# Moving one sine and its gating product within a step, and cutting the products by tile

### Which function is being tuned?

```python
scores = scale * np.matmul(q, k.transpose(0, 1, 3, 2))      # 4 batches, 8 heads, 576 x 576
kth = np.partition(scores, -32, axis=-1)[..., -32:-31]
scores = np.where(scores >= kth, scores, -1e9)
attn = softmax(scores); x = attn @ v                        # x becomes 2304 x 512
h = x @ w_in                                                # 2304 x 2048
g = h * np.cos(h)
x = g @ w_out                                               # 2304 x 512
...                                                         # top-1 mixture of 8 experts
```

### What was edited?

In step i = 5 the sine of groups 8 to 11 (`sine(m, 1, 0)`) moves on ScalarE from behind `copy_probs` to behind the exponentials, ahead of `below`. On GpSimd the gating product is no longer cut into pieces of two groups by 256 tokens, but of four groups by one tile of 128 tokens, tile 0 first. The first piece of i = 5 moves ahead of the masks; the others, and all of i = 3, stay behind `normalise`. TensorE's waits in `outputs` follow the new cut. The number of instructions stays the same.

```diff
@@ -399,28 +399,30 @@
                     nc.gpsimd.tensor_scalar(EX[:, u % 3, i * S:(i + 1) * S], EX[:, u % 3, i * S:(i + 1) * S], RD[:, u % 2, i:i + 1], 1.0,
                                             ALU.mult, ALU.mult).then_inc(s["probs_ready"], 1)
 
-            def gate(st, piece):
-
-                for m, i in block_at(st):
-                    if i in (3, 5):
-                        g = (i - 3) // 2
-                        f = g * 8 + piece * 2
-                        pool.wait_ge(s["cos_done"], m * 8 + 4 * g + 2 + piece // 2 + 1)
-                        nc.gpsimd.tensor_tensor(HS[:, f:f + 2, :], HS[:, f:f + 2, :], R[:, g, piece * 2:piece * 2 + 2, :],
-                                                ALU.mult).then_inc(s["gated_done"], 1)
+            def gate(st, i, piece):
+
+                for m in [m for m, at in block_at(st) if at == i]:
+                    g, (t, half) = (i - 3) // 2, divmod(piece, 2)
+                    f, tokens = g * 8 + half * 4, slice(t * P, (t + 1) * P)
+                    pool.wait_ge(s["cos_done"], m * 8 + 4 * g + 2 + half + 1)
+                    hs = HS[:, f:f + 4, tokens]
+                    nc.gpsimd.tensor_tensor(hs, hs, R[:, g, half * 4:half * 4 + 4, tokens], ALU.mult).then_inc(s["gated_done"], 1)
 
             for st in range(LOOP):
                 if 0 <= st - 1 < NS:
                     consts(st - 1)
                 if 0 <= st - 2 < NS:
                     denominators(st - 2)
+                gate(st, 5, 0)
                 if 0 <= st - 1 < NS:
                     mask(st - 1, 0)
                     mask(st - 1, 1)
                 if 0 <= st - 2 < NS:
                     normalise(st - 2)
                 for piece in range(4):
-                    gate(st, piece)
+                    gate(st, 3, piece)
+                for piece in range(1, 4):
+                    gate(st, 5, piece)
 
             def write_table(t):
                 pool.indirect_dma_start(
@@ -612,15 +614,19 @@
                     if i < 4:
                         copy_h(m, 4 * i)
                         copy_h(m, 4 * i + 1)
+                    if i == 5:
+                        sine(m, 1, 0)
                 if 0 <= st - 1 < NS:
                     below(st - 1, 0)
                     below(st - 1, 1)
                 if 0 <= u < NS:
                     copy_probs(u)
                 for m, i in dense:
-                    if i in (3, 5):
-                        for h in range(2):
-                            sine(m, (i - 3) // 2, h)
+                    if i == 3:
+                        sine(m, 0, 0)
+                        sine(m, 0, 1)
+                    if i == 5:
+                        sine(m, 1, 1)
                     if i < 4:
                         copy_h(m, 4 * i + 2)
                     if i in (2, 4):
@@ -992,8 +998,8 @@
                     if m == 0 and t == 0:
                         pe.wait_ge(s["ld_wout"], 16)
                 for f in range(f0, f0 + 4):
-                    if f % 2 == 0:
-                        pe.wait_ge(s["gated_done"], 8 * m + f // 2 + 1)
+                    if f % 4 == 0:
+                        pe.wait_ge(s["gated_done"], 8 * m + f // 8 * 4 + 2 * t + f % 8 // 4 + 1)
                     last = MM(HO[:, t, :], HS[:, f, t * P:(t + 1) * P], wout[:, f, :], start=f == 0, stop=f == NF - 1)
                 if f0 == NF - 4:
                     last.then_inc(s["dense_filled"], 1)
```

### What did one profiled run look like?

The page is one execution under the profiler, slowest core; times in us unless marked ns, Lnnn a source line. Parts: engine busy times, 40 slices in busy tenths (PEclk is TensorE's granted clock), DMA queues, the critical chain, the costliest instruction groups (busy, mean ns, idle before and its releaser), DMA issues.

```text
span 1298.3 us, 17520 instructions
## 1 busy us (share of the span) xinstructions
PE 1214.8 (94%) x5748; PEld 778.2 (60%) x5749; DVE 854.0 (66%) x1716; ACT 620.1 (48%) x1032; POOL 558.2 (43%) x625
## 2 busy tenths in 40 slices
PE   2668999999999999999999999998899999999996
PEld 1446758758658568578687586684444444444443
DVE  7999998898999999989989989063311111111110
ACT  3455775875766867767758667350011111111110
POOL 2444664564655755735647646226211111111120
PEclk9987999999999999999999999998999999999998
DMA  9000011100011000010100000007241344414000
GB/s 353 17 9 17 10 49 38 29 9 17 19 38 49 19 25 2 17 46 21 57 17 9 9 9 1 17 7 218 82 164 52 144 160 162 143 34 156 21 2 0
DMA packets 31626, 73.03 MB, mean 56 GB/s; under 512 B 5658, under 2 KB 5658, under 8 KB 31040
## 3 DMA queue, kind: packets, MB, share of 16 engines
q1 hardware_dynamic: 25984, 62.43, 13.9%
q0 software_dynamic: 5568, 9.65, 2.4%
HBM read 64.55 MB, written 11.45 MB: 59 GB/s over the span
## 4 chain that ended last, share of the span: by engine, by line
PE 67%; DVE 17%; issue 6%; POOL 5%; ACT 3%; DMA 1%; POOLq 0%; SPq 0%; ACTq 0%
PE dense_banks L1142 13%; PE score_banks L1123 13%; PE dense_banks L986 11%; PE dense_banks L997 10%; DVE tops L707 8%; DVE scores_left L709 7%; PE score_banks L936 4%; PE small_banks L975 4%; PE score_banks L948 3%; PE score_banks L1038 1%; POOL slot_table L426 1%; PE small_banks L1022 1%; PE small_banks L970 1%; POOL h_T L409 1%; POOL probs L399 1%
## 5 line engine op out<-in xcount | busy, mean ns | idle before, releaser
L707 DVE MAX8 tops<-scores_left 128x8 f32<-128x576 f32 x432 | 304.3, 745 | 0.0
L389 POOL TENSOR_TENSOR probs<-scores,probs 128x576 f32<-128x576 f32 x144 | 216.9, 1528 | 65.4 <-ACT probs L518 64.8
L997 PE MATMUL dense_banks<-weights,h_T 128*128 128x512 f32 x512 | 234.9, 602 | 10.3 <-POOL h_T L409 10.3
L986 PE MATMUL dense_banks<-x_T,weights 128*128 128x256 f32 x1024 | 234.9, 382 | 0.0
L709 DVE MATCH_REPLACE8 scores_left<-tops,scores_left 128x576 f32<-128x576 f32 x288 | 211.4, 741 | 0.0
L986 PEld LDWEIGHTS dense_banks<-x_T,weights 128*128 128x128 f32 x1024 | 190.1, 190 | 34.8 <-issue 11.1
L1142 PE MATMUL dense_banks<-weights,expert_h_T 128*128 (+1 forms) x400 | 184.8, 595 | 0.0
L1123 PE MATMUL score_banks<-weights,x_gathered_T 128*128 (+1 forms) x400 | 182.6, 599 | 0.9 <-DVE x_gathered_T L889 0.9
L997 PEld LDWEIGHTS dense_banks<-weights,h_T 128*128 128x128 f32 x512 | 93.0, 191 | 114.4 <-issue 95.8
L707 DVE MAX8 tops<-scores 128x8 f32<-128x576 f32 x144 | 101.4, 745 | 45.9 <-ACT scores L532 45.9
L894 DVE COPY expert_h_T<-dense_banks 128x512 f32<-128x512 f32 x25 | 17.3, 691 | 171.8 <-PE dense_banks L1133 171.8
(11 more groups left out here) (181 smaller groups left out, 1471.2 us busy)
## 6 DMA issues: line engine op xcount, KB each, us to landing
weights<-in_moe_w SPq DMA_DIRECT2D x16, 2048.0 KB, 13.5
k_T<-in_k_T SPq DMA_DIRECT2D x16, 320.0 KB, 3.1
v_rows<-in_v_blocks SPq DMA_DIRECT2D x16, 320.0 KB, 3.2
y_rows<-y_rows_sb SPq DMA_DIRECT2D x18, 256.0 KB, 2.0
q_T<-in_q_tiles SPq DMA_DIRECT2D x16, 256.0 KB, 3.0
weights<-in_moe_w_in SPq DMA_DIRECT2D x1, 4096.0 KB, 16.9
weights<-in_moe_w_out SPq DMA_DIRECT2D x1, 4096.0 KB, 24.5
q_T_blocks<-in_q_mixed SPq DMA_DIRECT2D x2, 512.0 KB, 3.8
```

What stands on the lines that cost most here:

```text
L389: nc.gpsimd.tensor_tensor(ex, SS[:, u % 3, i, :], ex, ALU.subtract).then_inc(s["masked_done"], 1)
L707: V.max(top, src).then_inc(s["tops_done"], 1)
L986: last = MM(HO[:, f % 2, 0:BT], win[:, kd, f * P:(f + 1) * P], XT[:, m % 2, kd, :], start=kd == 0, stop=kd == KD - 1)
L997: last = MM(HO[:, t, :], HS[:, f, t * P:(t + 1) * P], wout[:, f, :], start=f == 0, stop=f == NF - 1)
```

### How fast was the old version?

| | before |
|---|---|
| median time of 3 runs | 1300.22 us (1298.81 to 1301.62) |
| the profiled execution's own time, and its span | 1300.39 us, 1298.3 us |
| TensorE matmul busy | 1214.8 us (94%) |
| VectorE busy | 854.0 us (66%; nine tenths or more in most slices up to about 800 us) |
| ScalarE busy | 620.1 us (48%) |
| GpSimd busy | 558.2 us (43%) |
| granted TensorE clock | 0.98 of full speed over the span, 1.00 in the blocks between 231.5 and 810 us |
| one block of eight steps, 409.5 to 498.6 us | 89.1 us, TensorE busy 87.28, VectorE 85.66, ScalarE 63.35, GpSimd 52.79 us |

### What was expected?

Bound: TensorE and VectorE near balance, with a chain of waits from VectorE through GpSimd into TensorE. Less 7.6 us for five full waits and 1.3 us for two others, 1300.2 us becomes 1291.3 us, range 1288.0 to 1297.5 us.

### Did it help?

| | before | after |
|---|---|---|
| median time | 1300.49 us (6 runs) | 1289.49 us (6 runs, 1285.37 to 1290.65) |
| the profiled execution's own time, and its span | 1300.39 us, 1298.3 us | 1289.0 us, 1287.4 us |
| TensorE matmul busy | 1214.8 us | 1209.9 us |
| VectorE, ScalarE, GpSimd busy | 854.0, 620.1, 558.2 us | 853.7, 621.7, 559.3 us |

The account below looks back on a forecast made before the run.

Parts of the forecast that it names:

- each wait of 1.52 us would leave the path whole: Step 5 of a block: TensorE's wait for the second half's first product goes, 1.5 us off its chain per waiting block.
- The sine fits into ScalarE's wait: ScalarE ahead of the masks' Relu: table load 1.28 us plus sine 1.10 us, 2.38 us together, inside a 2.53 us wait.
- The strongest way to the other side: Relu between two sines needs a table load: two extra 1.28 us loads, 15 us in six blocks, about 1306 us; slower 0.07.
- masks and scalings may slip by under 1.3 us without a wait: GpSimd behind the early product: masks and scalings slip under 1.3 us; their exponentials follow the next score copy, nothing waits.
- a full step ahead of its use: GpSimd, first product ahead of the masks: it runs a full step before TensorE needs it.
- the term for the first and the last wait: The two waits of TensorE besides the full ones, 2.7 us together, should give about half, 1.3 us.
- The five full waits: TensorE's waits of 1.52 us for the gating product, some 5 of them, give 7.6 us.

### Why was the prediction right, and what it missed?

**The main cause of the measured outcome.** Before, TensorE stood still once in nearly every block, behind a queue on GpSimd: two masks, two scalings of the probabilities (1.46 us), then the first gating product (1.25 us). What released that queue last was VectorE, whose reciprocals the scalings waited for, 0.30 us after the masks had ended:

```profile
450.72 1.46 POOL L399 TENSOR_SCALAR probs<-probs,reciprocals 128x576 f32<-128x576 f32 x2 [0.30 <-DVE reciprocals L714]
```

So the product hung on VectorE only by its place; it uses none of its reciprocals. With the product moved ahead of the masks, and the sine that it uses moved ahead of the masks' Relu on ScalarE, TensorE never waits for a gating product (10.3 us in 7 waits before, none after), a block of eight steps takes 87.53 instead of 89.09 us at the same 87.2 us of matmuls, and the time falls from 1300.49 to 1289.49 us. For this place of the product the two moves are needed together: with the sine alone the kernel took 1301.52 us, with the product alone 1316.86, with the new cut of the products (four groups by one tile) alone 1301.14, and with both moves and the old cut (two groups by two tiles) 1290.91. A place for the product between the masks and the scalings was not run.

**That each wait of 1.52 us would leave the path whole: right.** It was argued from the chain of waits, which crossed from GpSimd into TensorE at that product, and from VectorE's slack behind it. The five blocks with a full wait shrank by 1.50 to 1.59 us, and VectorE followed: its idle time in a block fell from 3.44 to 1.96 us. TensorE had 1.82 us of idle time in a block of 89.09 us, so the wait was nearly all that could be won; 0.32 us, the wait for the copy of the probabilities, stays.

**The sine fits into ScalarE's wait: right.** The forecast was 2.38 us (table load 1.28, sine 1.10) into 2.53 us of waiting; the load and the sine took 1.28 and 1.15 us, and the Relu began 0.24 us behind GpSimd's constants, where it had begun 0.23 us behind them before.

**The strongest way to the other side, two more table loads of 1.28 us per block around the Relu: did not happen.** After the change the Relu follows a sine without any load, as it followed exponentials before. The Trainium skill says so in advance ("ScalarE: Activation LUTs", Table sets: the hidden batching unit): cheap functions such as relu, copy and abs are in every set. This trace agrees: 443.33 us, Relu between two sines, no load.

**That masks and scalings may slip by under 1.3 us without a wait: right.** Counted from the constants of the step, the masks ended 0.8 us and the scalings began 0.4 us later than before; with one product fewer behind them, the next constants came 9.74 us after these, against 10.54 us before. That this slack has an end shows in the kernel with the product moved but not the sine: masks 5 us late cost 2.3 us a block. The prediction also put the product a full step ahead of its use; it was done 3.5 us ahead, which is a third of a step and was enough.

**The gain was larger than the sum: the term for the first and the last wait was mis-sized.** The forecast was a gain of 8.9 us (1300.2 to 1291.3), and 11.0 us were measured. The five full waits were put at 7.6 us and gave 7.85. The first and the last wait together, 2.7 us in the list of waits, were put at "about half", 1.3 us, for no reason that the prediction gives; they gave 0.74 and 4.1 us. The last wait, 2.34 us, was wholly on the path: the attention's scores were all made, VectorE was idle throughout (0.00 us busy in the 5.44 us ahead of the matmuls), and from there to the late tiles (the last two tiles, whose dense work runs behind the attention) TensorE waited for nothing else. And the eight matmuls behind it ran 1.70 us longer, at a granted clock of 0.67. The prediction read the longest wait from the list of waits and priced none of the matmuls that followed it. With that block alone left as it was, the trace lost 4.9 us at this place, and the kernel took 1291.9 us. That the forecast still came within 1.8 us is in part luck: this term was 3.5 us too low, and 1.7 us of it were given back outside the blocks, 0.36 us ahead of them and 1.33 us behind them.

**What did not reach the end.** The traces are 12.26 us apart at the first matmul of the late tiles, and 10.9 us at the end. From there to the end the seven profiles of this study took 469.8 to 474.5 us (before 472.06, after 473.39), in the same instructions. In the first 46 us of it TensorE is busy throughout in all of them. The spread comes behind: in the wait for the first tile gathered through the slot table (1.65 to 4.45 us; 3.33 before, 4.45 after) and in what follows that wait (375.1 to 377.8 us; 376.2 before, 377.2 after), at a granted clock of 0.98 or 0.99. So the 1.33 us given back are inside what this stage varies by, and no step of the change has been shown to cause them.

### What carries over to other kernels?

When an engine waits for one small product, look for the whole queue in front of that product on its own engine, not only for its inputs: here the input was ready and the queue was the wait, and yet moving the product ahead of its input made a longer wait at the head of the queue (4.72 us). An idle gap on the engine that makes the input is a good place for it if both the operation and its table load fit in. And price separately a wait at the place where TensorE is already short of work: here the lower clock around it added 1.7 to 3.0 us to a wait of 2.3 us.

### What did the runs show of the hardware?

- In the last block, five kernels had two idle stretches of TensorE, of 1.5 and 2.3 us, with 1.5 us of work between them, and in all five the granted clock fell from full speed to half. In three it fell 0.4 to 1.0 us into the eight matmuls behind the second stretch, which took 5.40 us instead of 3.70. In two it fell inside the second stretch, 0.8 and 1.7 us ahead of the matmuls, which then took 6.66 and 6.25 us. The same pair of waits thus cost 1.7 to 3.0 us more, differently from kernel to kernel. Where the second stretch was 1.16 us (both moves, old cut), or was missing (the whole change), the clock stayed at 1.00. The 1.52 us waits in the blocks, between full stretches of work, lowered nothing (granted clock 1.00 over the blocks).
- The table load took 1.28 us; it began 0.02 us after ScalarE's instruction before it had ended, and the sine began 0.02 us after the load had ended. The Trainium skill ("ScalarE: Activation LUTs", What ACT_TABLE_LOAD costs) gives 1.283 us for the load, which agrees, and about 1.38 us more of draining for every switch; no such time stands on either side of the load in this trace, and a sum with 2.66 us would have put the Relu 1.4 us late, which was not seen.
